# Layer two of a fused mLSTM and MoE kernel: four groups of 256 tokens become two groups of 512

## The chip, the cores and the metric

The kernel runs on one core of one Trainium2 chip. Times are device microseconds; the time of the kernel before is the median of three runs, 442.22 us (433.04 to 442.3). Engines: TensorE (PE) multiplies, ScalarE (ACT) does functions and copies, VectorE (DVE) elementwise work, GpSimd (POOL) subtractions, SyncE (SP) issues most DMAs.

## The reference

Three stages in float32. A gated linear attention over 2 batches, 8 heads, 768 steps and head size 40 gives 1536 rows of 320 features. Then two feed-forward layers, each 320 to 2048 to 320:

```
x = attention output, 1536 x 320
h = x @ w_in;  g = h - tanh(h);              x = g @ w_out      # layer one
h = x @ w_in;  g = h * tanh(log1p(exp(min(h, 20)))) (h > 20: h); out = g @ w_out   # layer two
```

## The kernel before

The tokens come in G = 6 groups of 256: for chunk g of 128 steps (L = 128) the rows of both batches (NB = 2). A block is the 128 rows of one batch, so there are 12 blocks, and block n = 2g + b. Attention and layer one run group by group, interleaved on TensorE by an order that is written out by hand. `keep` puts layer one's result, block by block, into `x2`. The last group of layer one and the first inward unit of layer two overlap; after that only layer two is left.

**Precision.** Each float32 product is made of float32r parts: a high part (a ScalarE Copy with float32r output) and a low part (the rest, by subtraction). Inward (`project_in`, line 1172) a tile of 128 hidden features takes 8 matmuls: the 320 features are 2 full slices with three products each (hi*hi, hi*lo, lo*hi), and a third slice of 64 that is stored twice, in which two products cover all. The weights are stationary and the x columns move, 256 of them. Outward (`project_out`, line 1180) the activations of 128 tokens are stationary and 320 weight columns move, three matmuls for each tile of hidden features and batch.

**Units.** Layer two goes in units j = 0 to 11, two for each group (`half` 0 and 1), each with 8 of the 16 tiles of hidden features. The hidden values of two tiles, 2 x 256 columns, fill one PSUM bank; PU = 4 banks, `hidden2` (banks 4 to 7), hold a unit. The outward sums lie in `acc` (banks 0, 1); turned rows in `turn2` (banks 2, 3). The last group's sums are in `turn2` too. For each of a unit's four banks p:

- ScalarE: Exp into `soft` (`exps`, line 654); VectorE: copy of the bank to `hid` (line 1029) and clip (line 1030).
- ScalarE: four Lns (line 660), then four Tanhs (line 665), each set behind a table load.
- VectorE: product into `hid` (line 1037); ScalarE: high part (`highs_of`, line 673); GpSimd: low part (line 469).
- TensorE: `out_unit` (`low2` is its signal), then for every second unit ScalarE copies the sums to `out_sb` (`finish`, line 678) and SyncE stores them.

**Rows of the next group.** VectorE gathers two blocks of `x2` into `y` (`gather`, lines 882 and 883, the last 64 features twice), TensorE turns them (`turn_x2`, three transposes a block, line 1156), ScalarE makes the high part (`x_high`, lines 518 and 520), VectorE the low part (`x_low`, line 868).

**Order.** Each engine has one queue, in the order of the program, and waits on semaphores. TensorE's is: in 0; turn group 1; in 1; out 0; in 2; out 1; then a loop over g = 1 to 3 of in 2g+1, turn g+1, out 2g, in 2g+2, out 2g+1; then in 9, turn 5, out 8, in 10, in 11, out 9, out 10, out 11. An inward tile waits until VectorE has copied that bank of the unit before (`copied2`), and for `x2_ready` at its start.

Of the kernel before, what the change touches and what calls it, by code (L numbers as in the profile page):

```python
# [14 lines left out]
def build(nc, q_t, k_t, k_tok, v_tok, o_tok, gate_i, gate_f, w_in1, w_out1, w_in2, w_out2, out):  # L15
# [116 lines left out]
    out_sb = place("out_sb", [P, NB, DM], F32, wo_at + 4 * PU * 2048)  # L132
    assert 4 * PU * 2048 + NB * DM * 4 <= 2 * wo_size
# [9 lines left out]
    turn2 = bank[2:4]  # L143
    spread_banks = [[bank[0], bank[1], bank[3], intra], [intra, bank[3], bank[0], bank[1]]]
# [61 lines left out]
    last_sum, last_out = [s(f"last_sum{b}") for b in range(NB)], [s(f"last_out{b}") for b in range(NB)]  # L206
# [93 lines left out]
    def _(sp):  # L300
# [86 lines left out]
        with sp.Fori(0, G - 1) as g:  # L387
            store(g)
        for b in range(NB):
            sp.wait_ge(last_out[b], 1)  # L390
            sp.dma_start(out[bass.ds((G - 1) * L + b * CH * L, L), :], out_sb[:, b, :]).then_inc(stored, 16)
# [90 lines left out]
    def _(act_):  # L482
# [173 lines left out]
        def logs_and_tanhs(j, first=False):  # L656

            for p in range(PU):
                act_.wait_ge(clipped2, PU * j + p + 1)
                act_.activation(soft[:, p, :], soft[:, p, :], ACT.Ln, bias=1.0).then_inc(soft2, 1)  # L660
            if first:
                keep(G - 1)
            for p in range(PU):
                act_.wait_ge(soft2, PU * j + p + 1)
                act_.activation(soft[:, p, :], soft[:, p, :], ACT.Tanh).then_inc(tanh2, 1)  # L665
# [22 lines left out]
        exps(2)  # L688
        logs_and_tanhs(2)
        finish(0)  # L690
        highs_of(2, 0)
        with act_.Fori(1, G - 2) as g:
            exps(2 * g + 1)
            x2_high(g + 1)
            logs_and_tanhs(2 * g + 1)
            highs_of(2 * g + 1, 1)
            exps(2 * g + 2)
            logs_and_tanhs(2 * g + 2)
            act_.wait_ge(stored, 16 * NB * g)
            finish(g)  # L700
            highs_of(2 * g + 2, 0)
        exps(2 * G - 3)
        x2_high(G - 1)
        logs_and_tanhs(2 * G - 3)
        highs_of(2 * G - 3, 1)
        for half in range(2):
            exps(2 * G - 2 + half)
            logs_and_tanhs(2 * G - 2 + half)
            highs_of(2 * G - 2 + half, half)
        act_.wait_ge(stored, 16 * NB * (G - 2))  # L710
        finish(G - 2)
        act_.wait_ge(stored, 16 * NB * (G - 1))
        for b in range(NB):
            act_.wait_ge(last_sum[b], 1)
            act_.activation(out_sb[:, b, :], turn2[b][:, 0:DM], ACT.Copy).then_inc(last_out[b], 1)
# [3 lines left out]
    def _(dve):  # L719
# [323 lines left out]
        def products(j):  # L1043
            for p in range(PU):
                product(j, p)
# [8 lines left out]
        products(0)  # L1054
        x2_low(1)
        clips(1)
        products(1)
        clips(2)
        products(2)
        with dve.Fori(1, G - 1) as g:  # L1060
            gather(g + 1)
            clips(2 * g + 1)
            x2_low(g + 1)
            products(2 * g + 1)
            clips(2 * g + 2)
            products(2 * g + 2)
        clips(2 * G - 1)
        products(2 * G - 1)
# [3 lines left out]
    def _(pe):  # L1072
# [291 lines left out]
        def out_unit(j, half, g, first=False, dst=acc):  # L1364
            if half == 0 and not first:
                pe.wait_ge(final_ready, 2 * g)
            for p in range(PU):
                wait_split(pe, 12 + (half * PU + p) // 2, p % 2)
                pe.wait_ge(low2, PU * j + p + 1)
                for t in (2 * (half * PU + p), 2 * (half * PU + p) + 1):  # L1370
                    last = project_out(act2_hi[:, half, p, :], act2_lo[:, half, p, :], t, wo2_hi, wo2_lo, t == 0,
                                       t == FT - 1, dst)
                last.then_inc(outs2, 1)

        def last_unit(j):

            def add(p, batches):
                pe.wait_ge(low2, PU * j + p + 1)
                for t in (2 * (PU + p), 2 * (PU + p) + 1):
                    last = project_out(act2_hi[:, 1, p, :], act2_lo[:, 1, p, :], t, wo2_hi, wo2_lo, False,  # L1380
                                       t == FT - 1, turn2, batches)
                return last

            for p in range(PU - 1):
                add(p, range(NB))
            for b in range(NB):
                add(PU - 1, (b,)).then_inc(last_sum[b], 1)
# [6 lines left out]
        in_of(1, 0)  # L1394
        out_unit(1, 1, 0)
        with pe.Fori(1, G - 2) as g:
            in_of(g, 1)
            turn_x2(g + 1)
            out_unit(2 * g, 0, g)
            in_of(g + 1, 0)  # L1400
            out_unit(2 * g + 1, 1, g)
        in_of(G - 2, 1)
        turn_x2(G - 1)
        out_unit(2 * G - 4, 0, G - 2)
        in_of(G - 1, 0)
        in_of(G - 1, 1)
        out_unit(2 * G - 3, 1, G - 2)
        out_unit(2 * G - 2, 0, G - 1, True, turn2)
        last_unit(2 * G - 1)
# [42 lines left out]
```

## Time and profile before

| what | before |
|---|---|
| median of three runs | 442.22 us (433.04, 442.22, 442.3) |
| the profiled execution | 432.19 us, its span 430.3 us |
| TensorE busy | 425.4 us (99%) |
| ScalarE busy | 278.6 us (65%) |
| VectorE busy | 268.3 us (62%) |
| GpSimd busy | 163.4 us (38%) |
| granted TensorE clock | 1.0 |

The profile is of one execution. Matmuls are pipelined: their rows overlap, and the pace is read from the distance of starts or from the chain of work that ended last, not from their durations. In rows a name like `x_lo,wi_hi` stands for the operands; buffer numbers are left out, and `bank` is any PSUM bank.

### The profile page before, as it was taken

The numbers are of one execution on the slowest core, as the hardware profiler recorded it, in microseconds if no ns is written. First come the engines' busy times: TensorE is split into PE (matmuls) and PEld (weight loads), VectorE is DVE, ScalarE is ACT, GpSimd is POOL, SyncE is SP. The second block draws the span as 40 slices with busy tenths as digits, with TensorE's granted clock in tenths as the row PEclk, the third lists the DMA queues.
The fourth block names the chain that finished last, engine by engine and source line by source line (L and its number), as shares of the span: only waits on it lengthen the run. The fifth ranks groups of instructions, "written<-read, shape, count | busy, mean of one in ns | idle before, by whom it ended". The sixth has DMA issues, their size and how long they took to land.

```text
span 430.3 us, 9510 instructions
## 1 busy us (share of the span) xinstructions
PE 425.4 (99%) x3501; PEld 417.4 (97%) x3501; DVE 268.3 (62%) x547; ACT 278.6 (65%) x480; POOL 163.4 (38%) x133
## 2 busy tenths in 40 slices
PE   8999999999999999999999999999999999999997
PEld 5899999999999999999999999999999999999997
DVE  6877887486658648743536756566654574575460
ACT  5986556246425732632356689897779779778992
POOL 4468514222321422042239137432541452254144
PEclk9999999999999999999999999999999999999999
DMA  6992600240141018300044040000000000000001
GB/s 213 287 307 95 205 0 4 89 167 0 50 134 70 0 50 270 79 2 2 0 149 123 2 122 2 0 32 2 0 32 0 0 30 0 0 30 2 2 0 62
DMA packets 14861, 28.10 MB, mean 65 GB/s; under 512 B 1584, under 2 KB 7472, under 8 KB 14832
## 3 DMA queue, kind: packets, MB, share of 16 engines
q1 hardware_dynamic: 14444, 26.72, 19.9%
q10 hardware_dynamic: 388, 0.99, 0.8%
q8 instruction: 19, 0.31, 0.3%
q14 instruction: 10, 0.08, 0.1%
HBM read 25.71 MB, written 2.00 MB: 64 GB/s over the span
## 4 chain that ended last, share of the span: by engine, by line
PE 96%; DVE 1%; issue 1%; POOL 1%; ACT 1%; POOLq 0%; ACTq 0%
PE bank L1172 42%; PE bank L1180 39%; PE bank L1140 5%; PE bank L1111 3%; PE bank L1125 2%; PE bank L1156 2%; PE bank L1150 1%; PE bank L1309 1%; PE bank L1222 1%; DVE act_lo L225 1%; PE bank L1087 0%; PE bank L1214 0%; DVE act L874 0%; ACT act L527 0%; POOL qs L403 0%
## 5 line engine op out<-in xcount | busy, mean ns | idle before, releaser
L1172 PE MATMUL bank<-x_lo,wi_hi 128*128 128x256 f32 x528 | 141.8, 283 | 0.0
L1180 PE MATMUL bank<-wo_hi,act_hi 128*128 128x320 f32 x384 | 119.7, 312 | 0.2 <-DVE act_lo L225 0.2
L1180 PE MATMUL bank<-wo_hi,act_lo 128*128 128x320 f32 x384 | 118.6, 309 | 0.0
L1180 PE MATMUL bank<-wo_lo,act_hi 128*128 128x320 f32 x384 | 118.6, 309 | 0.0
L469 POOL TENSOR_TENSOR act_lo<-hid,act_hi 128x512 fp32r<-128x512 f32 x48 | 66.2, 1411 | 98.9 <-ACT act_hi L673 98.9
L1172 PE MATMUL bank<-x_hi,wi_hi 128*128 128x256 f32 x352 | 101.6, 288 | 0.6 <-DVE x_lo L868 0.6
L1172 PEld LDWEIGHTS bank<-x_lo,wi_hi 128*128 128x128 f32 x528 | 101.1, 191 | 0.0
L1172 PE MATMUL bank<-x_hi,wi_lo 128*128 128x256 f32 x352 | 99.6, 283 | 0.0
L225 POOL TENSOR_TENSOR act_lo<-act,act_hi 128x512 fp32r<-128x512 f32 x28 | 36.1, 1288 | 113.9 <-ACT act_hi L533 113.9
L1180 PEld LDWEIGHTS bank<-wo_hi,act_hi 128*128 128x128 f32 x384 | 72.2, 188 | 0.8 <-DVE act_lo L225 0.4
L1180 PEld LDWEIGHTS bank<-wo_lo,act_hi 128*128 128x128 f32 x384 | 72.3, 188 | 0.0
L1180 PEld LDWEIGHTS bank<-wo_hi,act_lo 128*128 128x128 f32 x384 | 72.1, 188 | 0.0
L1172 PEld LDWEIGHTS bank<-x_hi,wi_hi 128*128 128x128 f32 x352 | 67.3, 191 | 1.5 <-DVE x_lo L868 0.8
L1172 PEld LDWEIGHTS bank<-x_hi,wi_lo 128*128 128x128 f32 x352 | 67.4, 192 | 0.0
L527 ACT ACTIVATE act<-bank 128x512 f32<-128x512 f32 x48 | 28.7, 597 | 56.6 <-PE bank L1172 56.3
L874 DVE TENSOR_TENSOR act<-bank,act 128x512 f32<-128x512 f32 x48 | 33.1, 690 | 46.9 <-ACT act L527 46.6
L1037 DVE TENSOR_TENSOR hid<-hid,soft 128x512 f32<-128x512 f32 x48 | 30.0, 687 | 44.1 <-ACT soft L665 44.1
L533 ACT ACTIVATE act_hi<-act 128x512 fp32r<-128x512 f32 x48 | 30.2, 632 | 36.0 <-DVE act L874 36.0
L1172 PE MATMUL bank<-x_lo,wi_lo 128*128 128x256 f32 x176 | 49.8, 283 | 0.0
L654 ACT ACTIVATE soft<-bank 128x512 f32<-128x512 f32 x48 | 27.4, 596 | 23.0 <-PE bank L1172 22.6
L1029 DVE COPY hid<-bank 128x512 f32<-128x512 f32 x44 | 30.1, 684 | 18.2 <-ACT soft L654 12.5
L1030 DVE TENSOR_SCALAR soft<-soft 128x512 f32<-128x512 f32 x48 | 35.9, 750 | 2.6 <-ACT soft L654 2.6
(129 smaller groups left out, 662.8 us busy)
## 6 DMA issues: line engine op xcount, KB each, us to landing
stage<-w_out SPq DMA_DIRECT2D x8, 640.0 KB, 6.6
decay<-neg_top_rows SPq DMA_DIRECT2D x8, 512.0 KB, 3.7
stage<-w_in SPq DMA_DIRECT2D x6, 512.0 KB, 7.4
ks<-k_t SPq DMA_DIRECT2D x12, 160.0 KB
kt<-k_tok SPq DMA_DIRECT2D x6, 320.0 KB, 5.5
out<-out_sb SPq DMA_DIRECT2D x12, 160.0 KB, 1.8
v<-v_tok SPq DMA_DIRECT2D x5, 328.0 KB, 4.8
qs<-q_t SPq DMA_DIRECT2D x10, 160.0 KB
```

The lines of the kernel that those rows point to most:

```text
L225: eng.tensor_tensor(act_lo[:, p % RING, :], act[:, p % RING, :], act_hi[:, p % RING, :], ALU.subtract).then_inc(last_low if p == NP - 1 el ...
L469: pool.tensor_tensor(act2_lo[:, half, p, :], hid[:, p, :], act2_hi[:, half, p, :], ALU.subtract).then_inc(low2, 1)
L527: act_.activation(act[:, p % RING, :], hidden[p % 2][:, :], ACT.Tanh).then_inc(tanh_done, 1)
L533: act_.activation(act_hi[:, p % RING, :], act[:, p % RING, :], ACT.Copy).then_inc(highs, 1)
L654: act_.activation(soft[:, p, :], hidden2[p][:, :], ACT.Exp).then_inc(exps2, 1)
L874: dve.tensor_tensor(act[:, p % RING, :], hidden[p % 2][:, :], act[:, p % RING, :], ALU.subtract).then_inc(residues, 1)
L1029: dve.tensor_copy(hid[:, p, :], hidden2[p][:, :]).then_inc(copied2, 1)
L1030: dve.tensor_scalar(soft[:, p, :], soft[:, p, :], EXP20, None, ALU.min).then_inc(clipped2, 1)
L1037: dve.tensor_tensor(hid[:, p, :], hid[:, p, :], soft[:, p, :], ALU.mult).then_inc(prod2, 1)
L1140: last = pe.matmul(to[:, n * E:(n + 1) * E], decay[:, h, :], v1[:, h, :], start=True, stop=True)
L1172: last = pe.matmul(dst, w, x, start=(n == 0), stop=(n == len(parts) - 1))
L1180: last = pe.matmul(dst[b][:, 0:DM], a[:, t], w[:, j, :], start=(first and n == 0), stop=(last_tile and n == 2))
```

## The change

Groups 0 and 1 stay as they are (units 0 to 3). Groups 2 to 5 become two wide groups w = 0, 1 of four blocks (WB = 4, 512 tokens): blocks 4 to 7 and 8 to 11. A wide group has four units (j = 4 to 7 and 8 to 11) of four tiles of hidden features each; a tile's 512 columns fill one bank, so one `project_in` with 512 moving columns takes the place of two with 256. The sums of the four blocks lie in `wide_acc`, banks 0 to 3, which are `acc` and `turn2` together. The high and low parts of the rows go to `wide_hi` and `wide_lo`: for w = 0 in the memory of layer one's `act_hi` and `act_lo`, for w = 1 in the first two weight slots.

The blocks of w = 0 are turned in `turn2`: two between in 2 and out 1, two between in 3 and out 2. Those of w = 1 are turned one by one in `hidden2[0]`, the first bank of the inward units: block 8 in the middle of out 3 (behind its first tile), 9, 10 and 11 in out 4, 5 and 6. The inward unit after each (5 to 8) waits until the block's low part is made. `out_sb` has four blocks. The loops over g on SyncE, ScalarE, VectorE and TensorE are written out.

```diff
+    WB = 4
+    out_sb = place("out_sb", [P, WB, DM], F32, wo_at + 4 * PU * 2048)
+    assert 4 * PU * 2048 + WB * DM * 4 <= 2 * wo_size
+    x_bytes = 3 * WB * L * 4
+    wide_hi = [place("wide0_hi", [P, 3, WB * L], F32R, act_at + RING * 2048),
+               place("wide1_hi", [P, 3, WB * L], F32R, act_at - SLOTS * x_bytes)]
+    wide_lo = [place("wide0_lo", [P, 3, WB * L], F32R, act_at + 2 * RING * 2048),
+               place("wide1_lo", [P, 3, WB * L], F32R, act_at - (SLOTS - 1) * x_bytes)]
+    assert G == 6 and WB == PU and x_bytes == 3 * 512 * 4 <= RING * 2048
@@ -141,6 +148,7 @@
     sums_banks = bank[6:8]
     hidden2 = bank[4:8]
     turn2 = bank[2:4]
+    wide_acc = bank[0:4]
@@ -384,11 +392,18 @@
-        with sp.Fori(0, G - 1) as g:
+        def store_wide(w, i):
+            sp.dma_start(out[bass.ds((2 + 2 * w + i // NB) * L + i % NB * CH * L, L), :],
+                         out_sb[:, i, :]).then_inc(stored, 16)
+
+        for g in range(2):
             store(g)
-        for b in range(NB):
-            sp.wait_ge(last_out[b], 1)
-            sp.dma_start(out[bass.ds((G - 1) * L + b * CH * L, L), :], out_sb[:, b, :]).then_inc(stored, 16)
+        for i in range(WB):
+            sp.wait_ge(final_ready, 2 * NB + i + 1)
+            store_wide(0, i)
+        for i in range(WB):
+            sp.wait_ge(last_out[i], 1)
+            store_wide(1, i)
         sp.wait_ge(stored, 16 * NB * G)
@@ -653,13 +668,25 @@
-        def logs_and_tanhs(j, first=False):
+        def wide_high(n, src):
+
+            w, i = n // WB - 1, n % WB
+            cols_ = slice(i * L, (i + 1) * L)
+            act_.wait_ge(y2_turned, n + 1)
+            act_.activation(wide_hi[w][:, 0:2, cols_], src[:, 0:2 * P].rearrange("p (t n) -> p t n", t=2),
+                            ACT.Copy).then_inc(act_link, 1)
+            act_.activation(wide_hi[w][:, 2, cols_], src[:, 2 * P:3 * P], ACT.Copy,
+                            scale=low_half[:, 0:1]).then_inc(y2_high, 1)
+
+        def logs_and_tanhs(j, first=False, block_=None):
 
             for p in range(PU):
                 act_.wait_ge(clipped2, PU * j + p + 1)
                 act_.activation(soft[:, p, :], soft[:, p, :], ACT.Ln, bias=1.0).then_inc(soft2, 1)
             if first:
                 keep(G - 1)
+            if block_ is not None:
+                wide_high(block_, hidden2[0])
             for p in range(PU):
                 act_.wait_ge(soft2, PU * j + p + 1)
                 act_.activation(soft[:, p, :], soft[:, p, :], ACT.Tanh).then_inc(tanh2, 1)
@@ -686,33 +713,32 @@
         logs_and_tanhs(1)
         highs_of(1, 1, True)
         exps(2)
+        for b in range(NB):
+            wide_high(WB + b, turn2[b])
         logs_and_tanhs(2)
         finish(0)
         highs_of(2, 0)
-        with act_.Fori(1, G - 2) as g:
-            exps(2 * g + 1)
-            x2_high(g + 1)
-            logs_and_tanhs(2 * g + 1)
-            highs_of(2 * g + 1, 1)
-            exps(2 * g + 2)
-            logs_and_tanhs(2 * g + 2)
-            act_.wait_ge(stored, 16 * NB * g)
-            finish(g)
-            highs_of(2 * g + 2, 0)
...
+        exps(3)
         for b in range(NB):
-            act_.wait_ge(last_sum[b], 1)
-            act_.activation(out_sb[:, b, :], turn2[b][:, 0:DM], ACT.Copy).then_inc(last_out[b], 1)
+            wide_high(WB + NB + b, turn2[b])
+        logs_and_tanhs(3)
+        highs_of(3, 1)
+        for j in range(4, 12):
+            exps(j)
+            logs_and_tanhs(j, False, WB + j if j < 8 else None)
+            if j == 4:
+                act_.wait_ge(stored, 16 * NB)
+                finish(1)
+            if j == 8:
+                act_.wait_ge(stored, 2 * 16 * NB)
+                act_.wait_ge(outs2, 8 * PU)
+                for i in range(WB):
+                    act_.activation(out_sb[:, i, :], wide_acc[i][:, 0:DM], ACT.Copy).then_inc(final_ready, 1)
+            highs_of(j, j % 2)
+        act_.wait_ge(stored, 2 * 16 * NB + 16 * WB)
+        for i in range(WB):
+            act_.wait_ge(last_sum[i], 1)
+            act_.activation(out_sb[:, i, :], wide_acc[i][:, 0:DM], ACT.Copy).then_inc(last_out[i], 1)
@@ -1052,20 +1078,44 @@
+        def gather_block(n):
+
+            dve.wait_ge(y2_turned, n - 1)
+            dve.tensor_copy(y[:, n % NB, 0:DM], x2[:, n, :]).then_inc(y2_ready, 1)
+            dve.tensor_copy(y[:, n % NB, DM:DM + REM], x2[:, n, 2 * P:DM]).then_inc(y2_ready, 1)
+
+        def wide_low(n, src):
+
+            w, i = n // WB - 1, n % WB
+            cols_ = slice(i * L, (i + 1) * L)
+            dve.wait_ge(y2_high, n + 1)
+            dve.tensor_tensor(wide_lo[w][:, :, cols_], src[:, 0:3 * P].rearrange("p (t n) -> p t n", t=3),
+                              wide_hi[w][:, :, cols_], ALU.subtract).then_inc(x2_ready, 1)
+
         x2_low(1)
+        gather_block(4)
+        gather_block(5)
         clips(1)
         products(1)
         clips(2)
+        wide_low(4, turn2[0])
+        wide_low(5, turn2[1])
+        gather_block(6)
+        gather_block(7)
         products(2)
-        with dve.Fori(1, G - 1) as g:
-            gather(g + 1)
-            clips(2 * g + 1)
-            x2_low(g + 1)
-            products(2 * g + 1)
-            clips(2 * g + 2)
-            products(2 * g + 2)
-        clips(2 * G - 1)
-        products(2 * G - 1)
+        clips(3)
+        wide_low(6, turn2[0])
+        wide_low(7, turn2[1])
+        gather_block(8)
+        gather_block(9)
+        products(3)
+        for j in range(4, 12):
+            clips(j)
+            if j < 8:
+                wide_low(WB + j, hidden2[0])
+            if j < 6:
+                gather_block(6 + j)
+            products(j)
@@ -1361,7 +1411,7 @@
-        def out_unit(j, half, g, first=False, dst=acc):
+        def out_unit(j, half, g, first=False, dst=acc, ahead=None):
                 pe.wait_ge(final_ready, 2 * g)
             for p in range(PU):
@@ -1371,20 +1421,56 @@
                     last = project_out(act2_hi[:, half, p, :], act2_lo[:, half, p, :], t, wo2_hi, wo2_lo, t == 0,
                                        t == FT - 1, dst)
                 last.then_inc(outs2, 1)
+                if ahead is not None and p == 0:
+                    turn_ahead(ahead)
+
+        def turn_block(n, src):
+
+            pe.wait_ge(y2_ready, 2 * n - 2)
+            for t in range(3):
+                last = pe.transpose(src[:, t * P:(t + 1) * P], y[:, n % NB, t * P:(t + 1) * P], ident[:, :])
+            last.then_inc(y2_turned, 1)
+
+        def turn_ahead(j):
+
+            pe.wait_ge(copied2, PU * j + 1)
+            turn_block(WB + j, hidden2[0])
+
+        def in_wide(j):
+
+            w, q = j // PU - 1, j % PU
+            pe.wait_ge(x2_ready, min(2 * WB + j - 4, 3 * WB) if w == 0 else 3 * WB)
+            for p in range(PU):
+                pe.wait_ge(copied2, PU * j + p + 1 - PU)
+                project_in(hidden2[p][:, :], PU * q + p, wi2_hi, wi2_lo, wide_hi[w], wide_lo[w]).then_inc(in2_done, 1)
+
+        def add_wide(j, p, blocks):
+
+            q = j % PU
+            f = PU * q + p
+            pe.wait_ge(low2, PU * j + p + 1)
+            for b in blocks:
+                t = slice(b * L, (b + 1) * L)
+                for n, (a, w) in enumerate([(act2_hi, wo2_hi), (act2_hi, wo2_lo), (act2_lo, wo2_hi)]):
+                    last = pe.matmul(wide_acc[b][:, 0:DM], a[:, j % 2, p, t], w[:, f, :],
+                                     start=(f == 0 and n == 0), stop=(f == FT - 1 and n == 2))
+            return last
+
+        def out_wide(j, ahead=None):
+
+            if j % PU == 0:
+                pe.wait_ge(final_ready, 2 * NB if j == PU else 2 * NB + WB)
+            for p in range(PU):
+                add_wide(j, p, range(WB)).then_inc(outs2, 1)
+                if ahead is not None and p == 0:
+                    turn_ahead(ahead)
+
+        def last_wide(j):
 
             for p in range(PU - 1):
-                add(p, range(NB))
-            for b in range(NB):
-                add(PU - 1, (b,)).then_inc(last_sum[b], 1)
+                add_wide(j, p, range(WB))
+            for b in range(WB):
+                add_wide(j, PU - 1, (b,)).then_inc(last_sum[b], 1)
@@ -1392,21 +1478,27 @@
         in_of(1, 0)
+        for b in range(NB):
+            turn_block(WB + b, turn2[b])
         out_unit(1, 1, 0)
-        with pe.Fori(1, G - 2) as g:
-            in_of(g, 1)
-            turn_x2(g + 1)
-            out_unit(2 * g, 0, g)
-            in_of(g + 1, 0)
-            out_unit(2 * g + 1, 1, g)
-        in_of(G - 2, 1)
-        turn_x2(G - 1)
-        out_unit(2 * G - 4, 0, G - 2)
-        in_of(G - 1, 0)
-        in_of(G - 1, 1)
-        out_unit(2 * G - 3, 1, G - 2)
-        out_unit(2 * G - 2, 0, G - 1, True, turn2)
-        last_unit(2 * G - 1)
+        in_of(1, 1)
+        pe.wait_ge(x2_ready, WB + NB)
+        for b in range(NB):
+            turn_block(WB + NB + b, turn2[b])
+        out_unit(2, 0, 1)
+        in_wide(4)
+        out_unit(3, 1, 1, ahead=4)
+        for j in range(5, 8):
+            in_wide(j)
+            out_wide(j - 1, j)
+        for j in range(8, 11):
+            in_wide(j)
+            if j < 10:
+                out_wide(j - 1)
+        in_wide(11)
+        out_wide(9)
+        out_wide(10)
+        last_wide(11)
```

## Rows read from the trace of the kernel before

**Rows 1.** The page, parts 1 and 4: busy shares; the chain that ended last

```profile
PE 425.4 (99%) x3501; PEld 417.4 (97%) x3501; DVE 268.3 (62%) x547; ACT 278.6 (65%) x480; POOL 163.4 (38%) x133
...
PE 96%; DVE 1%; issue 1%; POOL 1%; ACT 1%; POOLq 0%; ACTq 0%
```

**Rows 2.** Chain in order of time: start, duration (us), what, count

```profile
338.63 7.04 PE bank L1180 x48
345.67 7.68 PE bank L1172 x64
353.35 0.66 PE bank L1156 x6
...
391.14 15.36 PE bank L1172 x128
406.50 21.14 PE bank L1180 x144
```

**Rows 3.** Waits of TensorE from 225 us on, one of two: total, times, longest

```profile
PE bank L1180 <- DVE act_lo L225: 0.2, 1, 0.2
```

**Rows 4.** Windows by stretch: busy us of each engine, TensorE clock, DMA

```profile
345.67:361.04 15.37, 15.37 (x121) 15.37 (x120) 8.42 (x18) 12.61 (x25) 5.77 (x4) 1.00 0.06 21
361.04:375.76 14.72, 14.72 (x115) 14.72 (x114) 8.48 (x14) 11.73 (x20) 5.48 (x4) 1.00 0.00 0
```

**Rows 5.** Chain, 11 to 17 us: a filler matmul with 512 bf16 columns

```profile
15.21 0.22 PE bank L1309
```

**Rows 6.** Timeline of VectorE: start, duration (us), line, what

```profile
339.96 0.42 DVE L1030 TENSOR_SCALAR soft<-soft 128x512 f32<-128x512 f32 x1
...
347.16 0.32 DVE L882 COPY y<-x 128x320 f32 x1
...
347.73 0.19 DVE L883 COPY y<-x 128x64 f32 x1
...
355.01 1.01 DVE L868 TENSOR_TENSOR x_lo<-bank,x_hi 128x384 fp32r<-128x384 f32 x2
```

**Rows 7.** Timeline of ScalarE, and of GpSimd (last line), same columns

```profile
333.96 0.57 ACT L654 ACTIVATE soft<-bank 128x512 f32<-128x512 f32 x1
...
338.67 0.60 ACT L654 ACTIVATE soft<-bank 128x512 f32<-128x512 f32 x1 [1.24 <-PE bank L1172]
...
342.79 1.28 ACT L665 ACT_TABLE_LOAD   x1
...
346.18 0.74 ACT L678 ACTIVATE out_sb<-bank 128x320 f32<-128x320 f32 x2
...
347.52 5.77 POOL L469 TENSOR_TENSOR act_lo<-hid,act_hi 128x512 fp32r<-128x512 f32 x4 [9.47 <-ACT act_hi L673]
```

**Rows 8.** Timeline of ScalarE: Copies between Ln and Tanh; a turned block

```profile
255.93 0.74 ACT L543 ACTIVATE x<-bank 128x320 f32<-128x320 f32 x2
...
353.88 0.38 ACT L518 ACTIVATE x_hi<-bank 128x256 fp32r<-128x256 f32 x1
354.14 0.37 ACT L520 ACTIVATE x_hi<-bank,low_half 128x128 fp32r<-128x128 f32 x1
```

**Rows 9.** Timeline of ScalarE in unit 1

```profile
269.84 0.63 ACT L660 ACTIVATE soft<-soft 128x512 f32<-128x512 f32 x1 [0.94 <-DVE soft L1030]
```

**Rows 10.** Timeline of the end: ScalarE, then GpSimd (last line)

```profile
398.85 0.60 ACT L654 ACTIVATE soft<-bank 128x512 f32<-128x512 f32 x1 [1.32 <-PE bank L1172]
...
427.65 0.44 ACT L715 ACTIVATE out_sb<-bank 128x320 f32<-128x320 f32 x1 [0.38 <-PE bank L1180]
...
418.73 5.29 POOL L469 TENSOR_TENSOR act_lo<-hid,act_hi 128x512 fp32r<-128x512 f32 x4 [5.99 <-ACT act_hi L673]
```

**Rows 11.** Stores of the result; GB/s moved in 40 slices (page)

```profile
L391 SPq DMA_DIRECT2D out<-out_sb x2: 342/342/342, 427.3 to 428.1; - x2
...
DMA to landing us min/median/max: 1.8/1.8/3.9
...
GB/s 213 287 307 95 205 0 4 89 167 0 50 134 70 0 50 270 79 2 2 0 149 123 2 122 2 0 32 2 0 32 0 0 30 0 0 30 2 2 0 62
```

More of the change, by code:

```diff
@@ L131, in build @@
     act2_lo = place("act2_lo", [P, 2, PU, 512], F32R, wo_at + 2 * PU * 2048)
-    out_sb = place("out_sb", [P, NB, DM], F32, wo_at + 4 * PU * 2048)
-    assert 4 * PU * 2048 + NB * DM * 4 <= 2 * wo_size
+    WB = 4
[7 more added lines that the diff above has]
+    assert G == 6 and WB == PU and x_bytes == 3 * 512 * 4 <= RING * 2048
     bank = [nc.alloc_psum_tensor(f"bank{n}", [P, 512], F32) for n in range(8)]
@@ L205, in build @@
     outs2, final_ready, stored = s("outs2"), s("final_ready"), s("stored")
-    last_sum, last_out = [s(f"last_sum{b}") for b in range(NB)], [s(f"last_out{b}") for b in range(NB)]
+    last_sum, last_out = [s(f"last_sum{b}") for b in range(WB)], [s(f"last_out{b}") for b in range(WB)]
     y2_ready, y2_turned, y2_high, x2_ready = s("y2_ready"), s("y2_turned"), s("y2_high"), s("x2_ready")
@@ L691, in _ @@
         highs_of(2, 0)
-        with act_.Fori(1, G - 2) as g:
-            exps(2 * g + 1)
-            x2_high(g + 1)
-            logs_and_tanhs(2 * g + 1)
-            highs_of(2 * g + 1, 1)
-            exps(2 * g + 2)
-            logs_and_tanhs(2 * g + 2)
-            act_.wait_ge(stored, 16 * NB * g)
-            finish(g)
-            highs_of(2 * g + 2, 0)
[L702 to L712, printed above, removed]
-        for b in range(NB):
-            act_.wait_ge(last_sum[b], 1)
-            act_.activation(out_sb[:, b, :], turn2[b][:, 0:DM], ACT.Copy).then_inc(last_out[b], 1)
+        exps(3)
+        for b in range(NB):
+            wide_high(WB + NB + b, turn2[b])
[17 more added lines that the diff above has]
+            act_.activation(out_sb[:, i, :], wide_acc[i][:, 0:DM], ACT.Copy).then_inc(last_out[i], 1)
     @block.vector
@@ L1373, in out_unit @@
                 last.then_inc(outs2, 1)
[L1375 to L1382, printed above, removed]
+                if ahead is not None and p == 0:
+                    turn_ahead(ahead)
```

## The prediction

> **What bounds the kernel.** I read the busy shares and the chain of waits first: TensorE is busy for 99% of the span and holds 96% of the chain that ended last [rows 1]. Busy is not the same as at its peak, since matmuls overlap and their rows are latencies. So I go by the chain in order of time, which shows the pace. In layer two it is nothing but TensorE pieces end to end: 7.68 us for an inward unit (x64, 0.120 us each), 7.04 us for an outward unit (x48, 0.1467 us each), 0.66 us for six transposes (0.110 us each), over and over, up to 427.64 [rows 2]. From 225 us on it waits twice, 0.2 us each [rows 3]. A cycle of two units takes 7.68 + 0.66 + 7.04 + 7.68 + 7.04 = 30.1 us with nothing between the pieces: 338.63 + 7.04 is 345.67, 345.67 + 7.68 is 353.35, and the two windows that follow each other add up to the same 30.1 [rows 2, 4]. ScalarE, the next busiest engine, works 12.61 us of 15.37 and 11.73 of 14.72 [rows 4]; it isn't the bound, but it is close enough that each step added to it must be followed.
>
> **The matmuls, which is where the time can move.** At 256 columns an instruction takes 0.120 us, at 320 it takes 0.1467: 0.0267 us for 64 columns, or 2.4 columns per ns, and 0.0133 us that doesn't depend on columns. The clock is granted in full (1.00) in these windows, the 2.4 GHz level [rows 4]. By that line a 512-column instruction takes 0.2133 + 0.0133 = 0.2267 us. Units 4 to 11 (groups 2 to 5) issue 8 x 64 = 512 inward matmuls of 256 columns; afterwards 8 x 32 = 256 of 512. An inward unit goes from 7.68 to 32 x 0.2267 = 7.25 us, and eight of them save 8 x 0.43 = **3.41 us**.
>
> No row shows an fp32r matmul of 512 columns. The nearest is the bf16 filler with 512 columns, 0.22 us a piece on the chain [rows 5], which sits on the line. Bounds: from below 0.2133, where the fixed part vanishes, so 256 x 0.0267 = 6.8 us saved; from above 0.240, twice the narrow one, nothing saved. A price above 0.240 can't be excluded by a row; I bound it by one more fixed part, 0.2533, which would lose 3.4 us. I take 0.2267, since both the line of fp32r rows and the bf16 row give it.
>
> The Trainium skill ("TensorE: Matmul & The Clock Gate", section "Back-to-back issue gap") gives an isolated gap of N/2.4 + 2.5 ns. That is 109 ns at 256 columns and 216 at 512, and by it the change would save 256 x (218.4 - 215.8) = 0.7 us only. This case's trace disagrees at 256: 0.120 us, a fixed part of 13 ns.
>
> **What stays the same on TensorE.** Outward units: 4 tiles x 2 halves x 2 batches x 3 = 48 matmuls before, 4 tiles x 4 blocks x 3 = 48 after, same shapes, 7.04 us. Transposes: 30 before (five calls of six), afterwards 6 + 8 x 3 = 30, at the same 0.110 us. The order of units around them (in j+1 between out j-1 and out j; in 10, in 11, out 9, out 10, out 11 at the end) is unchanged. Loops on four queues become straight code: the loop cycle above has no gap at its turn, so nothing is saved, and the straight code behind the loop (391.14 on) runs at the same pace [rows 2], so nothing is lost. SyncE's stores follow signals of ScalarE and are waited for a whole group later.
>
> **The new wait: rows turned in the first inward bank.** Units 5 to 8 may not start until the block that was turned into `hidden2[0]` (in the middle of the outward unit before) has been read by ScalarE and VectorE. TensorE's whole queue stands behind that wait. I place it from the end of an inward unit, 338.63. The turn itself waits for VectorE's copy of tile 0, which follows the Exp at 333.96 [rows 7] and is long past, and comes after a quarter of the outward unit, at +1.8 + 0.3 us. ScalarE's last Exp ends at +0.64, the table load and four Lns end at 342.77, +4.14 [rows 7]. A Copy between Ln and Tanh loads no table of its own, as the two at 255.93 show [rows 8]. Then come the two new copies to `wide_hi`: 0.38 and 0.37 us with starts 0.26 apart [rows 8], ready at +4.8. VectorE's clips are done by then (last one starts 339.96 [rows 6]), and its subtraction takes about 0.55 (two in 1.01 [rows 6]): +5.4. TensorE arrives at 7.04 + 0.33 = +7.37. Slack 1.9 us, so I cost the wait at **nothing**; what hides it is the rest of the outward unit.
>
> **ScalarE and VectorE chains.** The copies and gathers are moved, not multiplied: ten blocks' worth before and after. In units 4 to 7 ScalarE has one block (0.65 us) where it had two in every second unit; unit 4 also has `finish(1)` (0.64), unit 8 has four output copies (about 1.4 us). The first low part of a unit is at hand at 347.52 + 1.4 = +10.3 [rows 7], with 0.64 of it `finish`. In unit 8 it comes at about +11.1, in unit 4 at +11; the outward unit that wants it starts at +7.04 + 7.25 = +14.3 or later. Slack 3 us. The four copies of unit 8 need unit 7's sums (+7.04) and come behind the tanhs (+7.5), so they don't wait. In unit 1 the gathers of blocks 4 and 5 now stand ahead of the clips on VectorE: four copies, 347.16 to 347.92, 0.8 to 1.0 us [rows 6]. ScalarE already waits for VectorE there (0.94 us [rows 9]), so the chain of unit 1 slides 1 us; its highs would start at 269.84 + 1.6 (two Lns) + 1.3 (table) + 2.1 (Tanhs) + 1 = 275.8 and the first low part be done by 278. Outward unit 1 starts two cycles before 338.63, at 278.4, and 0.66 later for the new transposes ahead of it, so this too is hidden. In unit 2 the chain is 0.64 + 1.3 (two blocks) + 3.5 + 3.4 + 0.64 + 0.6 + 1.4 = +11.5 against 0.66 + 7.04 + 7.68 + 0.66 = +16: hidden.
>
> **The end is where cover runs out.** The last outward unit needs the low parts of unit 11. Counted from the end of inward unit 10 (398.82, half of 15.36 after 391.14), the first of them is at hand some 1.3 to 1.5 us (a quarter of 5.29, a little more for latency) after 418.73, at 420.2, +21.4, and TensorE wants it at 427.64 - 7.04 = 420.6, +21.8 [rows 2, 10]. All on the ScalarE path is elementwise (last Exp 398.85, behind it two more chains of Exp, Ln, Tanh, high) and doesn't shrink. TensorE's way shrinks by 0.43, to 7.25 + 14.08 = +21.3. The slack of 0.4 us is used up; I add **0.1**, with 0 and 0.3 as bounds. The four low parts come 1.3 us apart and are used 1.76 us apart, so nothing further is lost.
>
> **The tail.** Before, two stores of 160 KB left 0.8 us apart (427.3 and 428.1), the last behind ScalarE's copy at 427.65, and landed in 1.8 us [rows 10, 11]. Afterwards four leave 0.44 us apart, as each block's last sum is 3 matmuls and the copy takes 0.44. SyncE needs 0.34 to issue one [rows 11], so its queue keeps up. 640 KB in 1.3 us and landing is more than the 307 GB/s that the profile's best slice moved [rows 11]: at that rate 640 KB take 2.1 us, against 1.3 + 0.5 for the last one alone. Between 0 and 0.4 us; I take **0.2**.
>
> **Sum.** -3.4 + 0.1 + 0.2 = -3.1 us. The profiled execution took 432.19 (span 430.3 and 1.9 around it), so the same execution would take 429.1. The three runs shown are 433.04, 442.22 and 442.3: the profiled one belongs with the lowest, and the median is 10 us above it for a reason that no row shows. I take the reduction off the median: 442.22 - 3.1 = **439.1 us**. If the median of the new kernel falls beside 433 instead, it reads 429 to 430.
>
> **Rivals.** (a) *A wide instruction costs twice a narrow one*, 0.240: 432.5 on the profiled scale, 442.5 on the median's. For it: no fp32r row with 512 columns. Against it: the 0.22 filler. The page's 0.7 us above would land beside this rival. 12%. (b) *The wide instruction streams faster than its columns*, say 512 columns in the time of 320 (0.1467): 256 x (0.240 - 0.1467) = 23.9 us saved, 418.6 on the median's scale. For it: TensorE's busy rows overlap and say nothing on what limits a wide one. Against it: the filler, and the exact 2.4 columns per ns. 3%. The Trainium skill (same page and section) has such a figure, a sustained pace of about 131 ns for N=512, which would save 256 x (240 - 131) = 27.9 us; the 0.22 us of the filler speaks against it, and no row has a stream of wide ones. (c) *Slower: the wait on the turned block is exposed.* ScalarE gets more into units 4 to 7 than the one of [rows 7] had, and what it is late by moves the copies to `wide_hi`. If it is late by as much as a table load and four tanhs (342.79 to 346.18, 3.4 us [rows 7]), the block is ready at +8.8 against +7.37: 1.4 us at each of four places, 5.7 us, net +2.6: 434.8, or 444.8 on the median's scale. It costs from 1.9 us late on, and loses against before from 2.7. For it: ScalarE did start its first Exp 1 us late in that unit (333.96 [rows 7], with tile 0 ready at 332.9). Against it: it had caught up by the last one (338.67). 6%. (d) *Late by 4.9 us or more at those places*, over 2% slower: 3%. The forecast has the remaining 76%.
>
> **Chances and range.** Within 2% (8.8 us, about what a measurement of this kernel can tell from no change): the forecast, (a), (c). Faster by over 2%: (b), and the part of the forecast in which the median falls at the lower of the two values that one and the same kernel shows, 10% of the whole. Slower by over 2%: (d), and the same spread turned round, 3% of the forecast's. That gives 0.13 / 0.81 / 0.06. The range must take in 429 with the matmul bound (6.8 saved is 425.6, unlikely) and 442.5 of rival (a): 427.5 to 442.8.
>
> **What would show it.** Inward pieces of the chain should read 7.25 us x32 from unit 4 on; 7.68 is rival (a), 4.7 is (b). No TensorE wait on `wide_lo` at units 5 to 8; 1 us or more each is (c). The last outward unit should start within 0.3 us of its first low part. The last copy of ScalarE to the end of the span should be 2.2 us or up to 0.4 more. I am wrong in kind if TensorE idles over 3 us in layer two, or if the outward units no longer read 7.04.

## The result, and the profile after

The changed kernel takes 430.69 us, median of six runs (430.51 to 430.82); the kernel before, in the runs shown now, 437.63 (six runs, 432.06 to 442.32). About one execution in six of either kernel takes some 10 us more than the others (three of these six lie at 442.2 to 442.3), and such executions are left out of every ratio and median from here on. The ratio is **0.9962, 95% interval 0.9951 to 0.9972**: 1.6 us less, within 2%. The profiled execution took 430.82 with a span of 429.0, against 432.19 and 430.3 before: 1.3 us, where 3.1 was forecast. So the direction and the class are as forecast, the size is half.

The page, parts 1 and 4, of the changed kernel. TensorE is as busy as in [rows 1], but the chain that ended last now has 18% of other engines, mostly in two stretches (to 280 us and from 397 to 419) that end in a wait of TensorE:

```profile
PE 422.8 (99%) x3245; PEld 404.1 (94%) x3245; DVE 266.7 (62%) x547; ACT 278.2 (65%) x480; POOL 163.0 (38%) x133
...
PE 82%; ACT 8%; DVE 3%; issue 3%; POOL 2%; DMA 1%; POOLq 0%; ACTq 0%; DVEq 0%
```

The chain in order of time, with the columns of [rows 2], from outward unit 1 on:

```profile
280.12 7.28 PE bank L1230 x48
287.40 7.68 PE bank L1222 x64
295.08 0.66 PE bank L1431 x6
295.73 7.04 PE bank L1230 x48
302.77 7.28 PE bank L1222 x32
310.05 1.76 PE bank L1230 x12
311.81 0.33 PE bank L1431 x3
312.13 5.29 PE bank L1230 x36
317.42 7.28 PE bank L1222 x32
```

What to read first is the new unit: 32 matmuls in 7.28 us, 0.2275 us each, where 64 took 7.68. The outward unit 3 is cut by the turned block (1.76, 0.33, 5.29), and inward unit 5 follows at 317.42 with nothing between. The first line is an outward unit that takes 7.28 where all others take 7.04. It starts at 280.12; two cycles of 30.1 before [rows 2] it had started at 278.44 with the next inward unit at 285.48. That one now starts at 287.40. With 0.66 of transposes moved ahead, 287.40 - 285.48 - 0.66 = 1.26 us are lost there. TensorE was ready at 278.44 + 0.66 = 279.10, the low part that it wanted was made at 279.98, 0.88 later; the other 0.38 are the restart, 0.14 until the first matmul and 0.24 by which the unit is longer.

TensorE's waits from 225 us on (columns of [rows 3]):

```profile
PE bank L1230 <- POOL act_lo L484: 0.8, 1, 0.8
PE bank L1230 <- DVE act_lo L233: 0.2, 1, 0.2
PE bank L1222 <- DVE hid L1046: 0.2, 1, 0.2
PE bank L1455 <- POOL act_lo L484: 0.2, 1, 0.2
```

The second and third line were there before. New are 0.8 us on GpSimd's low part (outward unit 1) and 0.2 on the same at outward unit 11. These waits are counted from the modelled end of the matmul before, so each is less than what is lost there. The table of where the 3.1 us went:

| term | forecast | in the profile |
|---|---|---|
| eight inward units | -3.41 | 8 x (7.28 - 7.68) = -3.2 |
| wait at outward unit 1 | 0 | +1.26 |
| wait at outward unit 11 | +0.1 | +0.42 |
| tail | +0.2 | (429.0 - 426.54) - (430.3 - 428.09) = +0.25 |
| sum | -3.1 | -1.3 |

The 0.42 is taken from the experiment on the end order below.

### The profile page after: what moved, and what is told of

It reads as the page before. It is cut to its first block, busy times and chain, and to the rows that moved or that the text cites. A ratio compares the mean times of both kernels' runs of the same rounds, so it can differ in the third digit from the quotient of the medians.

```text
span 429.0 us, 8759 instructions
## 1 busy us (share of the span) xinstructions
PE 422.8 (99%) x3245; PEld 404.1 (94%) x3245; DVE 266.7 (62%) x547; ACT 278.2 (65%) x480; POOL 163.0 (38%) x133
## 4 chain that ended last, share of the span: by engine, by line
PE 82%; ACT 8%; DVE 3%; issue 3%; POOL 2%; DMA 1%; POOLq 0%; ACTq 0%; DVEq 0%
PE bank L1222 34%; PE bank L1230 23%; PE bank L1455 10%; PE bank L1190 5%; PE bank L1161 3%; PE bank L1175 2%; POOL act_lo L484 1%; ACT soft L692 1%; ACT soft L685 1%; PE bank L1200 1%; DMA stage<-w_out 1%; PE bank L1206 1%; ACT act_hi L700 1%; ACT L692 1%; ACT wo_hi L290 1%
## 5 line engine op out<-in xcount | busy, mean ns | idle before, releaser
L1222 PE MATMUL bank<-x_lo,wi_hi 128*128 128x256 f32 x336 | 90.3, 283 | 0.0
L1230 PE MATMUL bank<-wo_lo,act_hi 128*128 128x320 f32 x256 | 79.2, 309 | 0.0
L1222 PE MATMUL bank<-x_hi,wi_hi 128*128 128x256 f32 x224 | 65.5, 293 | 0.6 <-DVE x_lo L894 0.6
L1222 PEld LDWEIGHTS bank<-x_lo,wi_hi 128*128 128x128 f32 x336 | 64.3, 191 | 0.0
L1222 PE MATMUL bank<-x_hi,wi_lo 128*128 128x256 f32 x224 | 63.5, 283 | 0.0
L1230 PEld LDWEIGHTS bank<-wo_hi,act_hi 128*128 128x128 f32 x256 | 48.2, 188 | 1.9 <-issue 1.5
L1230 PEld LDWEIGHTS bank<-wo_lo,act_hi 128*128 128x128 f32 x256 | 48.3, 188 | 0.0
L1230 PEld LDWEIGHTS bank<-wo_hi,act_lo 128*128 128x128 f32 x256 | 48.1, 188 | 0.0
L1222 PEld LDWEIGHTS bank<-x_hi,wi_hi 128*128 128x128 f32 x224 | 42.8, 191 | 1.7 <-DVE x_lo L894 0.8
L1222 PEld LDWEIGHTS bank<-x_hi,wi_lo 128*128 128x128 f32 x224 | 42.9, 192 | 0.0
L669 ACT ACTIVATE soft<-bank 128x512 f32<-128x512 f32 x48 | 27.0, 597 | 19.5 <-PE bank L1222 19.3
```

The costliest lines, as they stand in the source:

```text
L669: act_.activation(soft[:, p, :], hidden2[p][:, :], ACT.Exp).then_inc(exps2, 1)
L1222: last = pe.matmul(dst, w, x, start=(n == 0), stop=(n == len(parts) - 1))
L1230: last = pe.matmul(dst[b][:, 0:DM], a[:, t], w[:, j, :], start=(first and n == 0), stop=(last_tile and n == 2))
```

## The experiments

The theory (A): VectorE's gathers of blocks 4 and 5, which the change puts ahead of the clips of unit 1, met a busy GpSimd, took four times what I had costed, and made the chain of unit 1 late by more than its slack. The rival (B): that chain was late for another reason, and of those one is in sight, as the last outward weights landed 0.5 us later in this execution (251.27 against 250.76). VectorE in the changed kernel, unit 1 (columns of [rows 6]):

```profile
264.48 1.09 DVE L894 TENSOR_TENSOR x_lo<-bank,x_hi 128x384 fp32r<-128x384 f32 x2 [2.83 <-ACT x_hi L535]
265.49 1.28 DVE L1084 COPY y<-x 128x320 f32<-128x320 f32 x1
266.69 1.56 DVE L1085 COPY y<-x 128x64 f32<-128x64 f32 x1
268.17 0.31 DVE L1084 COPY y<-x 128x320 f32<-128x320 f32 x1
268.41 1.57 DVE L1085 COPY y<-x 128x64 f32<-128x64 f32 x1
269.89 0.68 DVE L1055 COPY hid<-bank 128x512 f32<-128x512 f32 x1
...
273.29 0.42 DVE L1056 TENSOR_SCALAR soft<-soft 128x512 f32<-128x512 f32 x1
```

GpSimd in the same stretch:

```profile
261.28 5.30 POOL L484 TENSOR_TENSOR act_lo<-hid,act_hi 128x512 fp32r<-128x512 f32 x4 [5.39 <-ACT act_hi L700]
266.55 3.37 POOL L300 TENSOR_TENSOR wo_lo<-stage,wo_hi 128x640 fp32r<-128x640 f32 x2
278.47 5.67 POOL L484 TENSOR_TENSOR act_lo<-hid,act_hi 128x512 fp32r<-128x512 f32 x4 [8.55 <-ACT act_hi L700]
```

Four copies take from 265.49 to 269.98, 4.5 us, where [rows 6] had 0.8. The 64-column copy, 0.19 us there, takes 1.56 and 1.57, and ends at 268.25 and 269.98; GpSimd's two weight subtractions, 1.65 and 1.7 us from 266.55, end at about 268.2 and 269.92. The first copy ends at 266.77, and the low part that GpSimd was making at 266.58. So a copy that begins while a GpSimd instruction runs ends 0.05 to 0.2 us after it. The third copy began at 268.17, between two of GpSimd's instructions, and took 0.31. The clips behind them were quick then, 0.41 us each, as GpSimd was idle.

**Gathers behind the clips.**

```diff
         x2_low(1)
-        gather_block(4)
-        gather_block(5)
         clips(1)
+        gather_block(4)
+        gather_block(5)
         products(1)
```

> The changed kernel, but VectorE gathers blocks 4 and 5 behind the clips of unit 1 instead of ahead of them. Theory A (the gathers ahead of the clips took 4.4 us beside a busy GpSimd, 1.28 + 1.56 + 0.31 + 1.57, so the chain of unit 1 was late by more than its slack, and outward unit 1 waited): no wait of TensorE on the low part of unit 1, the outward unit 1 starts directly behind the two turned blocks and takes 7.04 instead of 7.28, gathers of 0.2 to 0.35 us each; 1.2 us less than the changed kernel, about 429.5 us. Theory B (the wait came from the late landing of the outward weights, 251.27 against 250.76, and the gathers were covered): same wait of 0.8 us, 430.7 us.

Measured: 429.73 us (429.53 to 430.21), ratio to before 0.9934, interval 0.9921 to 0.9948. That is under the changed kernel by 1.0 us in the times and by 1.2 in the ratios, whose intervals don't touch. In the profiled execution all of layer two comes 10 us later, for what happens in its first 30 us (last section), but its waits and its unit 1 can be read:

```profile
PE bank L1230 <- DVE act_lo L233: 0.2, 1, 0.2
PE bank L1222 <- DVE hid L1046: 0.2, 1, 0.2
PE bank L1455 <- POOL act_lo L484: 0.2, 1, 0.2
```

```profile
288.44 0.66 PE bank L1431 x6
289.10 7.04 PE bank L1230 x48
```

No wait on GpSimd at line 1230 (the one at the end, line 1455, is still there), and outward unit 1 directly behind the transposes in 7.04 us. The gathers, beside an idle GpSimd, took 0.31 and 0.18 us. A holds: B would have kept the wait. The 0.5 us of the weights' landing were there in the changed kernel and in the one with both repairs below alike (VectorE's unit 1 begins at 264.48 and 264.40, 263.97 before), and without the slow gathers they cost nothing. Behind slow gathers they count in full: 0.5 of the 0.88 us by which the low part was late are theirs.

**GpSimd idle instead.** The gathers stay where the change put them, and the last weight subtraction goes from GpSimd to VectorE.

```diff
-    POOL_UNITS = (0, 2, 3, 4, 5, 6, 7, 8, 9, 10, 11, 14, 15)
+    POOL_UNITS = (0, 2, 3, 4, 5, 6, 7, 8, 9, 10, 11, 14)
...
-        split_low(pool, 15)
...
         gather_block(5)
         clips(1)
+        split_low(dve, 15)
         products(1)
```

> The changed kernel, gathers of blocks 4 and 5 ahead of the clips as changed, but the last weight subtraction (unit 15 of the weights, 3.4 us on GpSimd from 266.55) is done by VectorE behind the clips of unit 1. Theory A (the gathers are slow only while GpSimd works): the gathers that start after GpSimd's low parts end at 266.6 take 0.2 to 0.35 us, the four together 2 us or less instead of 4.4; outward unit 1 doesn't wait or under 0.3 us; 429.6 us. Theory B (the gathers are slow for another reason, such as the source rows): still 4.4 us and the same wait, 430.7 or more, as VectorE has 1.6 us more to do.

Measured: 429.63 us, ratio 0.9929 (0.9915 to 0.9943). The subtraction takes VectorE 1.55 us behind the clips. The profiled execution, 430.41, has all of layer two 0.8 us later than that of the kernel with both repairs below. VectorE, then GpSimd:

```profile
266.41 1.28 DVE L1083 COPY y<-x 128x320 f32<-128x320 f32 x1
267.61 0.18 DVE L1084 COPY y<-x 128x64 f32<-128x64 f32 x1
267.71 0.31 DVE L1083 COPY y<-x 128x320 f32<-128x320 f32 x1
267.94 0.18 DVE L1084 COPY y<-x 128x64 f32<-128x64 f32 x1
```

```profile
262.20 5.30 POOL L484 TENSOR_TENSOR act_lo<-hid,act_hi 128x512 fp32r<-128x512 f32 x4 [5.39 <-ACT act_hi L699]
```

GpSimd's low parts end at 267.50. The copy that began before that took 1.28 us, the three behind it 0.18, 0.31 and 0.18, 1.7 us for all four; the wait of outward unit 1 is gone. The same copies of the same rows stand at the same place in the program, and only GpSimd's work beside them differs: it is that which makes them slow. The Trainium skill ("SBUF — State Buffer", section "Who interferes with whom") states it so: VectorE and GpSimd share a pair of SBUF ports under an exclusive lock, copies and `tensor_scalar` in a two-port mode take it, and the other engine is blocked for the whole instruction. The trace agrees, with the end times above: 268.25 against 268.2, 269.98 against 269.92.

**One part alone, in the kernel before.** Nothing wide; only the gathers of group 2 stand where the change puts them.

```diff
         x2_low(1)
+        gather(2)
         clips(1)
         products(1)
...
-        with dve.Fori(1, G - 1) as g:
-            gather(g + 1)
+        for g in range(1, G - 1):
+            if g > 1:
+                gather(g + 1)
             clips(2 * g + 1)
```

> The kernel before with one part of the change alone: the gathers of group 2 (four copies) stand ahead of the clips of unit 1, where the change has them; VectorE's loop over g written out; nothing wide, no turned blocks moved. Theory A (gathers beside a busy GpSimd cost VectorE over 4 us instead of 1.0, net 2.5 to 3 us in the chain of unit 1): outward unit 1 would start at 278.44, its first low part is late at 279.5 to 280, so TensorE waits 1.1 to 1.6 us and restarts 0.24 slower: 1.3 to 1.8 us slower than the kernel before, ratio 1.003 to 1.004. Theory B (my estimate of 1.0 us for the gathers is right, and the wait in the changed kernel came from something else): no wait, ratio 1.000.

Measured: 433.95, 434.21 and 434.7 us, ratio 1.0044, interval 1.0027 to 1.0062: +1.9 us. The wait is there without anything else of the change:

```profile
PE bank L1182 <- POOL act_lo L469: 1.5, 1, 1.5
```

The four copies take 1.29, 1.57, 0.32 and 1.56 us here too. Outward unit 1 starts at 280.22, where it had started at 278.44, and takes 7.28 instead of 7.04: 1.78 + 0.24 = 2.0 us lost, which is the difference of the spans (432.3 and 430.3). The weights landed 0.6 us later in this execution as well, so as above a part of it is theirs. The changed kernel pays less, as two blocks' transposes ahead of the unit cover 0.66.

**The order at the end.** TensorE gets unit 10's inward part 7 us earlier.

```diff
-        for j in range(8, 11):
-            in_wide(j)
-            if j < 10:
-                out_wide(j - 1)
+        in_wide(8)
+        out_wide(7)
+        in_wide(9)
+        in_wide(10)
+        out_wide(8)
         in_wide(11)
         out_wide(9)
```

> The changed kernel with another order of TensorE at the end: in 9, in 10, out 8, in 11, out 9, out 10, out 11 (was in 9, out 8, in 10, in 11, out 9, out 10, out 11). Theory A (0.3 to 0.4 us is lost at the start of outward unit 11, since the two elementwise chains of units 10 and 11 from the end of inward unit 10 are as long as in 11, out 9 and out 10 together): in 10 ends 7 us earlier, the last chain has 4 to 5 us of slack, the gap of 0.3 us ahead of outward unit 11 goes, 430.3 us. Theory B (that gap is no wait but a feature of the last unit, whose queue restarts after a semaphore): the gap stays, 430.7 us. Theory C (in 10 right behind in 9 has to wait for the copies of unit 9): a new wait of 0.5 us or more in in 10, over 431.

Measured: 430.38 us, ratio 0.9949 (0.9935 to 0.9963). The intervals of this and of the changed kernel overlap, so the runs alone don't decide; the profile does. Its chain at the end, with outward units 9, 10 and 11 in one piece up to the last tile of the first block:

```profile
397.25 7.28 PE bank L1222 x32
404.52 19.81 PE bank L1455 x135
```

It ends at 424.33. The changed kernel, with everything up to inward unit 9 (375.68) at the same times:

```profile
417.18 1.53 POOL act_lo L484
...
418.76 5.99 PE bank L1455 x39
...
424.84 0.82 ACT out_sb L741 x2
...
426.10 0.44 ACT out_sb L741
```

Outward unit 11 starts at 418.76, 0.05 us behind the first low part (417.18 + 1.53), and the same point is reached at 424.75: 0.42 us later. A holds, B and C fall: the gap goes when the low part is early, so it is the wait and the restart behind it, and inward unit 10 behind 9 has none.

**Two halves instead of one wide matmul.** All else as changed.

```diff
-                project_in(hidden2[p][:, :], PU * q + p, wi2_hi, wi2_lo, wide_hi[w], wide_lo[w]).then_inc(in2_done, 1)
+                for c in (slice(0, 256), slice(256, 512)):
+                    last = project_in(hidden2[p][:, c], PU * q + p, wi2_hi, wi2_lo, wide_hi[w][:, :, c],
+                                      wide_lo[w][:, :, c])
+                last.then_inc(in2_done, 1)
```

> The changed kernel, each inward bank of units 4 to 11 filled by 2 x 8 matmuls of 256 columns instead of 8 of 512; all else (order, waits, banks, tail) as changed. Theory A (a 512-column matmul takes 0.2275 us, two of 256 take 0.240; the rest of the change costs 1.9 us): inward units back to 7.68 us, +3.2 us, less up to 0.4 since the last chain gets its cover back: 433.5 us, 1.4 us slower than the kernel before. Theory B (the width brings little and the rest of the change costs little): 431 to 432.

Measured: 434.0 us (433.39 to 434.33), ratio **1.0034**, interval 1.0021 to 1.0046; 3.3 us over the changed kernel by the times, 3.1 by the ratios, 2.6 by the spans of the profiled executions (431.6 and 429.0). Its last two inward units:

```profile
392.18 15.36 PE bank L1222 x128
407.54 19.82 PE bank L1458 x135
```

15.36 us for 128, as before the change, and no gap ahead of the outward pieces: with the longer inward units the wait at outward unit 11 is gone, the one at outward unit 1 is still there (0.7 us). So the inward pieces take 3.2 us more, of which the end gives 0.42 back, 2.8; the runs, at 3.1 to 3.3, are somewhat over that. What was rearranged costs 1.5 us by this ratio (1.3 by the spans, 431.6 - 430.3), and the narrower cover at the end, which comes of width itself, costs the 0.42.

**Both repairs.**

> The changed kernel with both repairs: gathers of blocks 4 and 5 behind the clips of unit 1, and the end order in 9, in 10, out 8, in 11, out 9, out 10, out 11. If the two losses are separate, they add up: no TensorE wait in layer two behind unit 0, 1.2 + 0.35 us less than the changed kernel, 429.2 us, ratio to the kernel before 0.992. If the early repair only moves the end wait (the same chain late elsewhere), the gain is that of one of them, 429.5 to 430.4.

Measured: 429.19 us (429.13 to 429.97), ratio 0.9934, interval 0.9921 to 0.9947. In the profile TensorE has no wait in layer two but two of 0.2 us at its start, and the span is 427.4, 1.6 less than changed: the two losses (1.26 and 0.42) add up. It has the shortest span of the study and is 0.66% under the kernel before; by the ratios alone it isn't told from the two repairs of unit 1 (0.9934 and 0.9929), so that the second repair adds to the first is seen in the profile only.

**The last store from another queue.**

```diff
-        for i in range(WB):
+        for i in range(WB - 1):
             sp.wait_ge(last_out[i], 1)
             store_wide(1, i)
...
+        act_.wait_ge(last_out[WB - 1], 1)
+        i = WB - 1
+        act_.dma_start(out[bass.ds((4 + i // NB) * L + i % NB * CH * L, L), :],
+                       out_sb[:, i, :]).then_inc(stored, 16)
```

> As the kernel with both repairs, but ScalarE issues the store of the last block itself, SyncE the other three. Theory A (of the tail's 0.25 us, a part is SyncE's queue: four issues 0.44 us apart, the last one at 0.15 us after its block is copied): the span ends 0.1 to 0.2 us earlier, 429.0 us. Theory B (the tail is the landing of 640 KB): same as with both repairs.

Measured: 429.53 us, ratio 0.9934 (0.9919 to 0.9949): not told from the one with both repairs. The last copies, first with both repairs (span 427.4), then with the store moved (span 427.7):

```profile
424.46 0.44 ACT out_sb L741
```

```profile
424.89 0.44 ACT out_sb L741
```

427.4 - 424.90 = 2.50 us of tail, 427.7 - 425.33 = 2.37 with the store on ScalarE's queue. That is 0.13 for A, but the rest of the kernel was 0.43 us later in that execution (from 256.28 against 255.85 at inward unit 1, before anything that this edit touches), and the runs don't show it. Left open.

**The changed kernel once more.**

> The changed kernel itself once more, on the chip of the other runs of this call: 430.7 us, ratio 0.996.

Measured: 431.43 us (430.61 to 432.0 in nine of twelve runs; one took 822, without a known cause), ratio 0.9977, interval 0.9968 to 0.9987. The first measurement gave 430.69 and 0.9962, and the two intervals overlap only at the edge. So the change is worth 1 to 1.6 us. One and the same kernel differs by 0.7 us here, so a difference of that size between kernels measured at different times carries no weight. The kernel with both repairs was measured together with this one: 0.9934 against 0.9977 is 1.9 us, clear of it.

## Why the prediction was right in kind and off in size

- **The matmul price** was right: 0.2275 us against 0.2267 from the line through 256 and 320 columns. The rest of 0.2 us in the sum is 8 x 0.03. Rival (a), no gain from width, falls with the inward pieces of 7.28 and with the two halves; rival (b) as well. The prediction quotes two figures of the Trainium skill for 512 columns, 216 ns isolated and 131 ns sustained ("TensorE: Matmul & The Clock Gate", section "Back-to-back issue gap"). The trace agrees with neither: 227.5 ns in a stream of wide ones.
- **The wait on the turned block** cost nothing, as forecast. ScalarE's part in unit 4 (columns of [rows 7]), the Exp that ends the unit and the two copies:

```profile
310.09 0.60 ACT L669 ACTIVATE soft<-bank 128x512 f32<-128x512 f32 x1 [1.21 <-PE bank L1222]
...
314.10 0.36 ACT L676 ACTIVATE wide_hi<-bank 128x256 fp32r<-128x256 f32 x1
314.36 0.36 ACT L678 ACTIVATE wide_hi<-bank,low_half 128x128 fp32r<-128x128 f32 x1
```

  The inward unit ended at 310.05 and the copies at 314.72, +4.7 against +4.8 forecast; TensorE came at +7.37. Rivals (c) and (d) have no row.
- **The step that failed** is the one on unit 1: "four copies, 347.16 to 347.92, 0.8 to 1.0 us", "so the chain of unit 1 slides 1 us", "so this too is hidden". The price of the copies was read where GpSimd was only just starting on 347.52, and carried to a place where it works from 261.28 to 269.92 without a break. They took 4.5 us, the clips behind them won back 1.9 (3.8 instead of 5.7), the weights' landing added 0.5, and the first low part came at 279.98 and not at 278; TensorE was ready at 279.1. The warning stood close to the rows that I had used: the last clip at 339.96 takes 0.42 us with GpSimd idle, and ScalarE's wait of 0.94 in [rows 9] came from clips that, beside the same GpSimd work, took up to 1.2 in the trace of before:

```profile
266.89 1.20 DVE L1030 TENSOR_SCALAR soft<-soft 128x512 f32<-128x512 f32 x1
```

- **The end** was right in mechanism, and its size was just outside the bound: the chain of two units is as long as TensorE's way, and it cost 0.42 us, with 0.3 as my upper bound. Beside the 0.1 of lateness the restart behind a wait costs TensorE some 0.3 us, which I had not priced: outward unit 11 begins 0.05 us behind its low part, and its first 39 matmuls take 5.99 us where 39 x 0.1467 is 5.72. At outward unit 1 the same restart cost 0.38.
- **The tail** was right: +0.25 against +0.2. SyncE's issues take 0.44 us each here, not 0.34, and the landing 1.9, not 1.8:

```profile
L396 SPq DMA_DIRECT2D out<-out_sb x8: 332/442/461, 376.6 to 426.7; - x8
...
DMA to landing us min/median/max: 1.8/1.9/1.9
```

- **The point of 439.1** was taken off a median of 442.22 that no row explained, and is 8.4 us over what was measured. The measured time lies inside the range only since the range was laid around both 433 and 442, and which of them the six runs would show was luck. The profiled scale, 429.1, was the better one, and missed by 1.7 us, which is the table above: 1.26 us of the forecast 3.1 were lost at a place that the prediction had called hidden.

## What to carry to other kernels

Price an instruction that is moved from a row that has the same company, not only the same shape: on VectorE an SBUF to SBUF copy that begins while a GpSimd instruction runs lasts until that instruction ends (1.57 us instead of 0.19). It isn't so for every overlap: in [rows 6] the copies up to 347.92 were quick though GpSimd's instruction is shown from 347.52 on, and no run here separates which of the two was held up there. When an instruction is moved ahead of others in a queue, find the place where that queue's chain has least slack and look at that one first. And when a long stage of the bounding engine gets shorter, look at the end of the program: chains that were just covered there aren't any more.

## What the runs showed of the hardware

The profiled execution of the kernel with the gathers behind the clips took 439.59 us, and all that it has more lies in its first 30 us. Its chain at the start, with filler matmuls of 512 bf16 columns (line 1359) and the attention's sums (line 1190):

```profile
16.15 1.56 PE bank L1190 x8
17.72 0.43 PE bank L1359
...
27.42 0.23 PE bank L1359
```

The same lines in the changed kernel's profiled execution:

```profile
11.24 0.82 PE bank L1190 x8
12.05 0.22 PE bank L1359
```

0.43 us for a filler is 1.2 columns per ns, the pace of the lower of TensorE's two levels, until 27 us; 0.22 is that of the higher, 2.4 GHz, which the changed kernel's execution has from 6 us on. The granted clock in the windows of that stretch reads 1.00 nonetheless, so here the pace tells the level and the clock column doesn't. TensorE shows as busy without a stop from 5 to 25 us in this execution; one of the windows (us, TensorE busy, clock, DMA share, GB/s):

```profile
20.00:25.00 5.00, 5.00 (x47) 1.00 0.36 110
```
 The first inward matmuls of layer one started at 29.3 against 19.3, and these 10 us are the whole difference. A second profiled execution, of the changed kernel in its repetition (440.65 us), has the same. What keeps TensorE at the lower level there is open. That the kernel before loses its 10 us in the same way is inferred from the equal amount; no such execution of it was profiled. Ten microseconds are six times what the change is worth.
